# A convolution and MLP kernel whose moving operands lie 128 bytes further in SBUF

**Profile.** How to read it: one execution, slowest core, us unless ns; L and a number is a source line. 1 busy time by engine, 2 the same in 40 slices (tenths; PEclk the granted TensorE clock), 3 DMA queues, 4 the chain that set the end, 5 groups by cost and what they waited for, 6 DMA issues and landing times.

```text
span 1189.1 us, 20229 instructions
## 1 busy us (share of the span) xinstructions
PE 1157.5 (97%) x7407; PEld 930.4 (78%) x7407; DVE 870.8 (73%) x1294; ACT 633.3 (53%) x1194; POOL 16.8 (1%) x26
## 2 busy tenths in 40 slices
PE   2999999999999999999999999999999999999998
PEld 1887788877788787778787777887888777887876
DVE  4888797676886767887676886767887677976632
ACT  4575475553557535475553556534575443655433
POOL 4000000000000000000000000000000000000000
PEclk8899999999999999999999999999999999999999
DMA  9322221121221122220121211222211222210110
GB/s 233 69 76 63 68 75 37 45 76 55 75 68 34 55 68 62 68 70 29 59 76 54 76 54 35 68 68 63 67 51 43 63 67 63 68 52 30 50 39 24
DMA packets 37220, 74.14 MB, mean 62 GB/s; under 512 B 6182, under 2 KB 12085, under 8 KB 37141
## 3 DMA queue, kind: packets, MB, share of 16 engines
q1 hardware_dynamic: 33717, 67.61, 18.7%
q0 software_dynamic: 2880, 4.59, 1.9%
q10 hardware_dynamic: 544, 0.72, 0.2%
HBM read 24.12 MB, written 12.58 MB: 31 GB/s over the span
## 4 chain that ended last, share of the span: by engine, by line
PE 94%; DVE 3%; DMA 2%; SPq 0%; ACT 0%; issue 0%; ACTq 0%
PE h_bank L361 30%; PE h_bank L369 15%; PE out_a L407 10%; PE out_b L420 10%; PE out_a L409 10%; PE out_a L408 10%; PE out_b L421 10%; DMA x_high<-x_high 1%; DVE conv L652 1%; DVE term L647 1%; DVE g_low L675 1%; DMA x_win<-in_x_lanes 0%; DMA x_low<-x_low 0%; DMA x_win<-zeros 0%; SPq L210 0%
## 5 line engine op out<-in xcount | busy, mean ns | idle before, releaser
L504 ACT ACTIVATE g_full<-h_bank 128x512 f32<-128x512 f32 (+1 forms) x528 | 313.4, 594 | 475.3 <-PE h_bank L369 469.9
L675 DVE TENSOR_TENSOR g_low<-g_full,g_high 128x512 fp32r<-128x512 f32 (+1 forms) x528 | 338.4, 670 | 284.9 <-ACT g_high L505 282.7
L361 PE MATMUL h_bank<-x_high,w_in_high 64*128 64x512 f32 (+1 forms) x1584 | 312.9, 391 | 11.7 <-DMA x_high<-x_high 8.2
L505 ACT ACTIVATE g_high<-h_bank 128x512 fp32r<-128x512 f32 (+1 forms) x528 | 314.9, 597 | 0.0
L361 PE MATMUL h_bank<-x_high,w_in_low 64*128 64x512 f32 (+1 forms) x1584 | 308.8, 386 | 0.0
L369 PE MATMUL h_bank<-x_low,w_in_high 64*128 64x512 f32 (+1 forms) x1584 | 223.6, 386 | 2.1 <-DMA x_low<-x_low 2.1
L407 PE MATMUL out_a<-g_high,w_out_high 128*128 128x512 f32 (+1 forms) x528 | 209.2, 396 | 0.9 <-DVE g_low L675 0.9
L409 PE MATMUL out_a<-g_low,w_out_high 128*128 128x512 f32 (+1 forms) x528 | 205.2, 389 | 0.0
L420 PE MATMUL out_b<-g_high,w_out_rem 128*128 128x512 f32 (+1 forms) x528 | 204.1, 389 | 1.1 <-issue 1.1
L408 PE MATMUL out_a<-g_high,w_out_low 128*128 128x512 f32 (+1 forms) x528 | 205.1, 388 | 0.0
L421 PE MATMUL out_b<-g_low,w_out_rem 128*128 128x512 f32 (+1 forms) x528 | 203.4, 388 | 0.0
(11 more groups left out here) (44 smaller groups left out, 325.3 us busy)
## 6 DMA issues: line engine op xcount, KB each, us to landing
x_win<-in_x_lanes SPq DMA_DIRECT2D x31, 528.0 KB, 3.8
x_high<-x_high SPq DMA_DIRECT2D x124, 128.0 KB, 2.7
x_low<-x_low SPq DMA_DIRECT2D x124, 128.0 KB, 3.0
out_lanes<-rows_out SPq DMA_DIRECT2D x32, 384.0 KB, 2.3
gen<-in_gen_lanes SPq DMA_DIRECT2D x16, 224.0 KB, 3.7
w_in_low<-w_in_raw POOLq DMA_DIRECT2D x4, 384.0 KB, 7.6
w_out_raw<-in_w_out_main POOLq DMA_DIRECT2D x4, 256.0 KB, 6.3
w_out_low<-w_out_raw POOLq DMA_DIRECT2D x4, 256.0 KB, 3.8
```

Source lines behind the costliest of these rows:

```text
L361: nc.tensor.matmul(h, w[rows, slot, cols], x_high[rows, X_SLOTS[slot], n], start=slot == 0 and w is w_in_high, stop=False)
L504: nc.scalar.activation(g_full[:, j % FULL_RING, n], h, ACT.Silu)
L505: nc.scalar.activation(g_high[:, j, n], h, ACT.Silu).then_inc(g_high_ready, 1)
L675: nc.vector.tensor_tensor(g_low[:, j, n], g_full[:, j % FULL_RING, n], g_high[:, j, n].bitcast(F32), ALU.subtract).then_inc(g_low_ready, 1)
```

**Old kernel.**

| | before |
|---|---|
| median of 3 runs | 1189.52 us |
| the profiled execution's own time | 1190.87 us |
| span of the profile | 1189.1 us |
| TensorE matmul busy | 1157.5 us, 97% |
| TensorE weight load busy | 930.4 us, 78% |
| VectorE busy | 870.8 us, 73% |
| ScalarE busy | 633.3 us, 53% |
| mean granted TensorE clock | 0.993 |
| `x_high` x `w_in_high`, mean of one | 391 ns |
| `g_high` x `w_out_high`, mean of one | 396 ns |

**Reference program.**

```python
# x: (4, 4096, 192), weight_gen: (4, 4096, 8, 7), w_in: (192, 2048), w_out: (2048, 192)
w = exp(weight_gen - max(weight_gen, axis=-1)); w = w / (sum(w, axis=-1) + 1e-9)
x_pad = concatenate([zeros((B, 6, D)), x], axis=1)          # causal window of 7
conv = einsum('bshk,bskhg->bshg', w, windows_of(x_pad))     # 8 heads of 24 channels
h = conv.reshape(B * S, 192) @ w_in
g = h * (1 / (1 + exp(-h)))
out = g @ w_out
```

**Change tried.** One tensor of 32 fp32 elements in each partition (128 bytes) is declared ahead of `x_turned`. Nothing reads or writes it. All that is declared behind it lies 128 bytes further: `x_turned`, `x_high`, `x_low`, `g_full`, `g_high`, `g_low`, `rem_rows` and `rows_out`. The weights, `warm`, the softmax tensors, `x_win`, `conv` and `term` stay.

```diff
         conv = sb("conv", [P, TD])
         term = [sb(f"term{b}", [P, TD]) for b in range(TERMS)]
 
+        shift_operands = sb("shift_operands", [P, 32])
         x_turned = sb("x_turned", [P, 2, N])
         x_high = sb("x_high", [P, 4, N], F32R)
         x_low = sb("x_low", [P, 4, N], F32R)
```

**Forecast.** The prediction took TensorE's matmul cadence to bound the kernel. With no instruction, wait or transfer removed and the starts taken not to matter, its sum was 1189.5 us plus or minus nothing, between 1179 and 1200.

**Outcome.** The edit saved 2.2% of the run time.

The changed kernel takes 1163.41 us (median of 4 runs, 1162.18 to 1165.54), against 1189.92 us for the kernel before (median of 4, 1188.97 to 1191.38). The ratio is 0.9783, with a 95% interval of 0.977 to 0.9795: 26.5 us faster. The profiled execution of the changed kernel took 1162.8 us, and its span is 1161.0 us.

A forecast was written before the change was run, and what follows sets the result against it.

The forecast's parts named there:

- What bounds the kernel: Whole kernel: TensorE sets the time, 94% of the chain of waits, busy 200.00 of 200.00 us in the steady stretch.
- The 17 ns in each distance: 512-column matmul starts: about 0.017 us beyond one column per cycle, about 85 us over some 5,000 distances, expected to stay.
- both cross every place modulo 256 several times whatever their starts. I take it that the starts do not matter: TensorE's reading: moving operand sweeps 2,048 bytes, weight load 512, so the new placement changes nothing; same time, chance 0.57.
- The mirror case: TensorE's two reads obstruct each other before and stop after: 5 ns per matmul over 5,000, 1,165 us; chance of faster 0.22.
- The rival on the other side: TensorE's two reads, now beginning in the same place, obstruct each other: 25 us more, 1,214 us; chance of slower 0.21.

**Why the prediction was wrong.**

The forecast was no change, 1189.5 us between 1179 and 1200. The change brought 26.5 us.

**What bounds the kernel: right.** TensorE was the bound before and is after: busy for all of the 200 us from 100 to 300 us, at a granted clock of 1.00. VectorE's and ScalarE's operations kept their durations to 1 ns although their operands moved, and where both engines stood still, TensorE's distances between starts still fell from 232.6 to 226.7 ns.

**The 17 ns in each distance: rightly seen, wrongly judged to stay.** Between the starts of two matmuls of 512 columns the forecast saw 17 ns more than one column per cycle (213.3 ns) takes, and left them where they were. The starts in nanoseconds give 19.1 ns. Less than a third of that went: in a settled stretch the distance fell from 232.4 to 226.7 ns, and 13.3 ns are left.

**The step that failed: "both cross every place modulo 256 several times whatever their starts. I take it that the starts do not matter".** A matmul's 2,048 bytes of each partition and the 512 bytes of the weight load beside it do cover every place. But that does not make their starts indifferent: the two run beside each other thousands of times, and where the one stands when the other reaches a place can follow from the two starts (this picture is argued). Four kernels show that the starts, taken relative to each other, decide. With the weights moved by 128 bytes and x and g left alone, the kernel took 1162.78 us, the full gain. With weights and moving operands both moved by 128 bytes it took 1188.95 us, no gain. With the moving operands moved by 256 bytes it took 1189.01 us, no gain. With g alone moved it took 1173.21 us, with the new pace on g and the old one on x in the same execution. **The main cause of the measured time is therefore this: weights and moving operands now lie at the same place modulo 256 instead of 128 bytes apart, and each of the 4,712 distances between starts of matmuls of 512 columns is about 5 ns shorter on average.** From the traces, the stretches on x gave 11.5 us and those on g 12.5 us. The 304 distances of the first tile, with 256 columns, gained nothing: in its second half the settled distance went from 118.7 to 120.0 ns.

**The mirror case had the right direction.** Named with 1,165 us and a chance of 0.22 for faster, it says that the two reads get in each other's way at the old places and stop doing so at the new ones. Its sum, 5 ns times 5,000 distances, came out near the measured 1163.41 us, but its 5 ns were read from no row, so the close size is luck; and that the reads get in each other's way is not shown (below). The rival on the other side, that the same place is where the two reads get in each other's way, had the sign wrong for this kernel: with 512 columns the same place is the best of the four distances that were run. With 256 columns it is the worst (120.0 ns, against 113.3 ns with the moving operand 192 bytes behind).

**What stays open.** The runs show that the pace depends on the distance between the two operands, and that nothing beyond one column per cycle is left at half clock. In the start-up of the kernel before, at a granted clock of 0.50, pairs on x follow one another after 213 ns with 256 columns, one column per cycle of 1.2 GHz, and so they do in all seven other kernels, whatever the placement. The kernel with the moving operands shifted by 64 bytes, the slowest of all, also ran at 0.50 from 74.2 to 81.0 us, with 512 columns:

```profile
75.92 0.63 PE L362 MATMUL h_bank<-x_high,w_in_high 64*128 64x512 f32 x2
...
78.48 1.49 PE L370 MATMUL h_bank<-x_low,w_in_high 64*128 64x512 f32 x6
```

These are six distances in 2.56 us, 427 ns each, again one column per cycle. What in SBUF or in TensorE's reading makes one of the two wait at full clock was not measured; that it is a conflict of the two reads is argued from the distance alone. Nor do the runs say why the order of the four distances is another with 256 columns.

The Trainium skill, page "SBUF — State Buffer", section "Who interferes with whom", gives TensorE two independent read ports, one for the moving operand and one for the weights, and has contention on VectorE's and GpSimd's shared pair only. By that the placement could change nothing; here it changed the time by 2.2%, so the measurement decides: the pace of the two reads side by side is not independent of where they lie to each other. The page "TensorE: Matmul & The Clock Gate", section "Back-to-back issue gap", of the Trainium skill gives about 216 ns for one gap at 512 columns and full clock, and about 131 ns sustained; the best settled distance in these runs, with float32r operands, 512 columns and a weight load for each matmul, was 226.7 ns, and for this kernel the measurement decides.

**What to carry to other kernels.**

Where TensorE is the bound and each matmul has a weight load of its own, the distance between starts in a settled stretch, set against one column per cycle, says what there is to gain. If some of it is left, the places of weights and moving operands in the partition are worth trying, by an unused tensor of 64, 128 or 192 bytes between them: it costs these bytes and nothing else, and between the best and the worst of four distances there were 2.6% here (0.9783 against 1.0042 of the kernel before). Which distance is best has to be tried for the number of columns in use: with 512 columns it was 0 bytes, with 256 columns 192 bytes. Such a gain is easily had or lost by accident, since any tensor declared or resized ahead of the operands moves them; a comparison of two kernels that differ in their declarations should keep the operands' places modulo 256.

**What the runs showed of the hardware that was not expected.**

- The distances between matmul starts are a deterministic sequence. Two kernels in which weights and moving operands lie alike relative to each other, one pair at 0 and one at 128, gave the same 39 distances in a row to the nanosecond.
- At distance 0 the sequence locks after some starts, at 226.67 ns or 544 cycles; at distance 64, 128 and 192 it goes on wavering: 226, 229, 232 ns in turn, then 228 to 241 ns, then 231 and 236 ns in turn.
- The effect has a direction: with 512 columns 64 bytes of distance cost 2.2 ns against the best, and 192 bytes 6.6 ns.
- The best distance depends on the number of columns. With 256 columns, 192 bytes give 113.3 ns or 272 cycles (16 more than columns), and 0 bytes 120.0 ns or 288 cycles (32 more, as with 512 columns).
- A change of 2.2% in the kernel's time shows in no single row of the timeline: 232 and 227 ns are both 0.23 us there. It is seen only over many distances.
